# Two stacked feed-forward blocks in split fp32r: a correction product moved to 64-row array tiles, and the up projection in batches of four chunks

## Chip, cores and metric

The kernel runs on one core of a Trainium2 chip. The metric is the time of one execution on the device in microseconds; the profile and trace are of one execution taken by the hardware profiler. Line numbers (L221) are those of the kernel before.

## What is computed

A causal filter of seven taps over the sequence (its weights are a softmax over the taps, one set for each of 8 heads), then two feed-forward blocks one after the other, on 16384 tokens of 192 features, with 2048 hidden features:

```python
def _moe_ref(x, w_in, w_out):
    h = x @ w_in
    r = np.maximum(h, 0.0)
    g = r * r
    return (g @ w_out).astype(np.float32)

def _moe2_ref(x, w_in, w_out):
    h = x @ w_in
    g = np.maximum(0.01 * h, h)
    return (g @ w_out).astype(np.float32)

def reference(**kwargs):
    ...
    attn_out = _attn_ref(**attn_kwargs)      # the filter
    x = attn_out.reshape(B * S, D)
    x = _moe_ref(x=x, **moe_kwargs)
    return _moe2_ref(x=x, **moe2_kwargs)
```

## The kernel before

**Tiles and phases.** The tokens are cut into 32 tiles of 512, with features on partitions and tokens along the free dimension. Block A (the first, squared ReLU) and block B (the second, leaky ReLU) of a tile are each a phase of 16 chunks; a chunk is 128 of the 2048 hidden features. The phases follow each other as A0, A1, B0, A2, B1, A3, ..., A31, B30, B31: 64 in all, 62 of them inside or next to a loop over t of two phases each. `source` says which of the two input buffers a phase reads, `sums` which pair of PSUM banks it writes.

**Split precision.** Every product is made of fp32r matmuls (fp32 data rounded to fewer bits) of a rounded high part and a low part, the remainder. 192 features are 128 plus a rest of 64. The rest's input tile `in_rest` holds the high part on partitions 0 to 63 and the low part on 64 to 127, and the weights `win_rest_hi` and `win_rest_lo` hold the same 64 rows twice, so that one matmul of 128 rows makes the products with both halves.

**A chunk on TensorE.** `up` (L206 to L223) makes the chunk's hidden sum in one of four PSUM banks `h_ps` with five matmuls of 128 x 128 weights and 512 columns, L218 to L222; L221 is `win_rest_lo` times `in_rest`, that is, low weights of the rest times its high and its low input. `down` (L225 to L241) makes five more, L236 to L241, into the output sums. `phase` (L243) writes the order out: up of chunk c + 3 (LAG), then down of chunk c; at the end of a phase the ups are those of the next phase (`then`). Before an up TensorE waits for the act of the chunk four earlier (L217), for chunk 0 also for the input's splits (L214, L215).

**The other engines, per chunk.** ScalarE takes the hidden sum out of PSUM (`activate`, L290, act, two buffers), VectorE squares it or applies the leaky ReLU (`nonlinear`, L452 and L454, g, four buffers), ScalarE rounds it to g_hi (`round_hi`, L298) and VectorE subtracts to get g_lo (`rounded_off`, L459), four buffers each. In both engines' order, L331 to L340 and L472 to L481, the second step of chunk c - 1 follows the first step of chunk c; side work is hung behind a chunk by a dictionary from chunk number to work:

```python
            with sc.Fori(0, tiles - 2) as t:
                n0 = 2 * CHUNKS * t + 2 * CHUNKS
                phase(B, n0, {3: lambda: leave_psum(A, n0, t + 1),
                              13: lambda: split_hi(A, t + 2, n0)})
                phase(A, n0 + CHUNKS, {3: lambda: leave_psum(B, n0 + CHUNKS, t),
                                       6: lambda: split_hi(B, t + 1, n0 + CHUNKS)})
```

**Side work.** `leave_psum` (ScalarE, L324 and L329) and `add_rest` (VectorE, L469) take a phase's output sums out of PSUM. `split_hi` (ScalarE, L310 and L313) and `split_lo` (VectorE, L439 and L442) make the input parts of a coming phase. `conv_tap` (VectorE, L427 and L431) is the filter: 14 operations in each B phase for the tile two ahead. At the start ScalarE and GpSimd (`split_weights_hi`, L381 to L389) split the weights in eight quarters, while phase 0 runs. TensorE starts with 20 matmuls for warming up (L257). SyncE loads x and stores the output (`load_x`, `store_out`) once a tile.

Of the kernel before, what the change touches and what calls it, by code (L numbers as in the profile page):

```python
# [29 lines left out]
P = 128  # L30
TILE = 512
LAG = 3
RING = LAG + 1
# [5 lines left out]
def build(nc, x, taps, w_in, w_out, out):  # L39
# [8 lines left out]
    assert width == TAPS - 1 + TILE and 2 * REST == P and CHUNKS % RING == 0 and tiles >= 4  # L48

    with ExitStack() as ctx:  # L50
# [40 lines left out]
        in_rest = [sb(f"in_rest{i}", [P, TILE], F32R) for i in range(2)]  # L91

        act = sb("act", [P, ACT_RING, TILE])
        g = sb("g", [P, RING, TILE])
        g_hi = sb("g_hi", [P, RING, TILE], F32R)
        g_lo = sb("g_lo", [P, RING, TILE], F32R)

# [4 lines left out]
        h_ps = [psum(f"h_ps{i}") for i in range(RING)]  # L102
# [101 lines left out]
        @block.tensor  # L204
        def _(pe):
            def up(m, c, n, tile, first=False, last=False):  # L206

                f = slice(c * P, (c + 1) * P)
                h = h_ps[c % RING][:, :]
                i, before = source(m, tile, last)  # L210
                if first and c % QC == 0:
                    pe.wait_ge(w_lo_ready, 4 * (c // QC) + 2)
                if c == 0:
                    pe.wait_ge(in_hi_ready[i], 2 * before + 2)  # L214
                    pe.wait_ge(in_lo_ready[i], 2 * before + 2)  # L215
                if c >= RING or not first_phase(n, c):
                    pe.wait_ge(act_ready, n - RING + 1)  # L217
                nc.tensor.matmul(h, win_lo[m][:, f], in_hi[i][:, :], start=True, stop=False)  # L218
                nc.tensor.matmul(h, win_hi[m][:, f], in_hi[i][:, :], start=False, stop=False)  # L219
                nc.tensor.matmul(h, win_hi[m][:, f], in_lo[i][:, :], start=False, stop=False)  # L220
                nc.tensor.matmul(h, win_rest_lo[m][:, f], in_rest[i][:, :], start=False, stop=False)  # L221
                nc.tensor.matmul(h, win_rest_hi[m][:, f], in_rest[i][:, :], start=False,  # L222
                                 stop=True).then_inc(h_ready, 1)  # L223

            def down(m, c, n, tile, first=False, last=False):  # L225

                w_hi, w_rest, w_lo = (wout[m][:, c, k * P:(k + 1) * P] for k in range(3))
                hi, lo = g_hi[:, c % RING, :], g_lo[:, c % RING, :]
# [29 lines left out]
            for c in range(LAG):  # L258
                up(A, c, c, 0, first=True)
            phase(A, 0, 0, lambda c, n: up(A, c, n, 1), first=True)  # L260
            phase(A, CHUNKS, 1, lambda c, n: (pe.wait_ge(w_lo_ready, 8 * QUARTERS),
                                              up(B, c, n, 0)))
            with pe.Fori(0, tiles - 2) as t:
                n0 = 2 * CHUNKS * t + 2 * CHUNKS
                phase(B, n0, t, lambda c, n: up(A, c, n, t + 2))
                phase(A, n0 + CHUNKS, t + 2, lambda c, n: up(B, c, n, t + 1))
            n0 = 2 * CHUNKS * (tiles - 1)
            phase(B, n0, tiles - 2, lambda c, n: up(B, c, n, tiles - 1, last=True))
            phase(B, n0 + CHUNKS, tiles - 1, last=True)
# [3 lines left out]
        def _(sc):  # L273
# [11 lines left out]
            def activate(m, c, n):  # L285

                sc.wait_ge(h_ready, n + 1)
                if c >= ACT_RING or not first_phase(n, c):
                    sc.wait_ge(g_ready, n - ACT_RING + 1)
                nc.scalar.activation(act[:, c % ACT_RING, :], h_ps[c % RING][:, :],  # L290
                                     ACT.Relu if m == A else ACT.Copy).then_inc(act_ready, 1)

            def round_hi(c, n):

                sc.wait_ge(g_ready, n + 1)
                if c >= RING or not first_phase(n, c):
                    sc.wait_ge(down_done, n - RING + 1)
                nc.scalar.activation(g_hi[:, c % RING, :], g[:, c % RING, :], ACT.Copy).then_inc(g_hi_ready, 1)  # L298

            def split_hi(m, tile, left=None, last=False):  # L300

                main, rest = (conv, conv_rest) if m == A else (y[A], y_rest[A])
                i, _ = source(m, tile, last)
                if left is not None:
                    sc.wait_ge(h_ready, left)
                if m == A:
                    sc.wait_ge(conv_step[0], TAPS * tile + TAPS)
                else:
                    sc.wait_ge(y_ready[A], 2 * tile + 2)
                nc.scalar.activation(in_hi[i][:, :], main[:, :], ACT.Copy).then_inc(in_hi_ready[i], 1)  # L310
# [20 lines left out]
            def phase(m, n0, side):  # L331

                for c in range(CHUNKS):
# [5 lines left out]
                    if c in side:  # L339
# [15 lines left out]
            phase(A, CHUNKS, {3: lambda: leave_psum(A, CHUNKS, 0),  # L355
                              4: lambda: split_weights_hi(6), 7: lambda: split_weights_hi(7),
                              12: lambda: split_hi(B, 0, CHUNKS)})
# [7 lines left out]
            phase(B, n0, {3: lambda: leave_psum(A, n0, tiles - 1),  # L365
                          8: lambda: split_hi(B, tiles - 1, n0, last=True)})
            phase(B, n0 + CHUNKS, {3: lambda: leave_psum(B, n0 + CHUNKS, tiles - 2)})
# [26 lines left out]
        def _(ve):  # L394
# [39 lines left out]
            def split_lo(m, tile, last=False):  # L434
# [3 lines left out]
                ve.wait_ge(in_hi_ready[i], 2 * before + 1)  # L438
                nc.vector.tensor_tensor(in_lo[i][:, :], main[:, :], in_hi[i][:, :].bitcast(F32),  # L439
                                        ALU.subtract).then_inc(in_lo_ready[i], 1)  # L440
                ve.wait_ge(in_hi_ready[i], 2 * before + 2)
# [3 lines left out]
            def nonlinear(m, c, n):  # L445

                ve.wait_ge(act_ready, n + 1)
                if c >= RING or not first_phase(n, c):
                    ve.wait_ge(g_lo_ready, n - RING + 1)
                a, out_g = act[:, c % ACT_RING, :], g[:, c % RING, :]  # L450
# [5 lines left out]
            def rounded_off(c, n):  # L456

                ve.wait_ge(g_hi_ready, n + 1)
                nc.vector.tensor_tensor(g_lo[:, c % RING, :], g[:, c % RING, :], g_hi[:, c % RING, :].bitcast(F32),  # L459
                                        ALU.subtract).then_inc(g_lo_ready, 1)  # L460
# [37 lines left out]
            phase(A, CHUNKS, {3: [lambda: add_rest(A, 0)], 12: [lambda: split_lo(B, 0)]})  # L498
            with ve.Fori(0, tiles - 2) as t:
                n0 = 2 * CHUNKS * t + 2 * CHUNKS  # L500
                side = convolve(t + 2, [0, 1, 2, 2, 4, 4, 5, 6, 7, 8, 9, 10, 11, 12])
                side[3] = [lambda: add_rest(A, t + 1)]
                side[13] = [lambda: split_lo(A, t + 2)]
                phase(B, n0, side)
                phase(A, n0 + CHUNKS, {3: [lambda: add_rest(B, t)],
                                       7: [lambda: split_lo(B, t + 1)]})
            n0 = 2 * CHUNKS * (tiles - 1)
            phase(B, n0, {3: [lambda: add_rest(A, tiles - 1)],
                          9: [lambda: split_lo(B, tiles - 1, last=True)]})
            phase(B, n0 + CHUNKS, {3: [lambda: add_rest(B, tiles - 2)]})  # L510
# [34 lines left out]
```

## Time and profile before

| | |
|---|---|
| time, median of 3 runs | 2366.13 us (2363.89 to 2367.49) |
| the profiled execution: its own time, from the first to the last instruction (span) | 2360.8 us |
| median less span (what lies around the span) | 5.3 us |
| matmuls, and weight loads | 10260 each |
| HBM traffic | 20.08 MB read, 12.58 MB written |

Of the profiled execution the trace has no other time than its span. Busy time of TensorE counts a matmul from issue to its modelled end; matmuls overlap, so the groups of one line can't be added up to the engine's busy time. PE is the matmul side of TensorE, PEld its weight loads, DVE VectorE, ACT ScalarE, POOL GpSimd, SP SyncE. Idle time of an engine that isn't the bottleneck costs nothing.

### The profile page before, as it was taken

Reading aid. Unit: us, or ns where it says so; the run is one execution under the profiler, and the core shown is the slowest. Engines: PE = TensorE matmul, PEld = TensorE weight load, DVE = VectorE, ACT = ScalarE, POOL = GpSimd, SP = SyncE. Lnnn points to the kernel's source line nnn. Section 1 sums busy time; section 2 is a strip of 40 time slices with the busy share of each in tenths; the row PEclk is TensorE's granted clock in tenths of the full one; section 3 lists DMA queues with packets and bytes.
Section 4 is the critical chain, followed back from the end, with each engine's and each line's share of the span. In section 5 each row is a group of like instructions: output and inputs, shape, how many; then the busy total and the mean of one; then the engine's idle time right before and its main releaser. Section 6 shows DMA issues by size and latency. Waiting matters only on the chain.

```text
span 2360.8 us, 33130 instructions
## 1 busy us (share of the span) xinstructions
PE 2334.7 (99%) x10260; PEld 1928.3 (82%) x10260; DVE 1741.3 (74%) x2697; ACT 1297.4 (55%) x2331; POOL 59.7 (3%) x36
## 2 busy tenths in 40 slices
PE   6999999999999999999999999999999999999999
PEld 4788888888888888888888888888888888888887
DVE  8777777677777777777777767777777777777765
ACT  5555555555555555555555555555555555555554
POOL 7200000000000000000000000000000000000000
PEclk9999999999999999999999999999999999999999
DMA  3100000000000000000000000000000000000000
GB/s 107 39 14 13 0 13 13 13 13 10 4 13 13 13 13 0 13 13 13 13 0 13 13 13 13 13 0 13 13 13 13 0 13 13 13 13 4 10 7 14
DMA packets 21152, 32.86 MB, mean 14 GB/s; under 512 B 2705, under 2 KB 6801, under 8 KB 21137
## 3 DMA queue, kind: packets, MB, share of 16 engines
q1 hardware_dynamic: 20992, 32.66, 4.7%
q8 instruction: 8, 0.13, 0.0%
q14 instruction: 8, 0.06, 0.0%
q10 hardware_dynamic: 144, 0.01, 0.0%
HBM read 20.08 MB, written 12.58 MB: 14 GB/s over the span
## 4 chain that ended last, share of the span: by engine, by line
PE 96%; DVE 1%; issue 1%; ACT 0%; DMA 0%; POOL 0%; SPq 0%; ACTq 0%
PE y_rest_ps L239 10%; PE y_ps L241 10%; PE y_ps L240 10%; PE y_ps L236 10%; PE y_rest_ps L237 10%; PE h_ps L222 10%; PE h_ps L221 10%; PE h_ps L220 10%; PE h_ps L219 10%; PE h_ps L218 10%; DVE g_lo L459 0%; DMA stage_out<-w_out_a 0%; DVE g L452 0%; DVE conv_rest L431 0%; POOL win_lo L381 0%
## 5 line engine op out<-in xcount | busy, mean ns | idle before, releaser
L290 ACT ACTIVATE act<-h_ps 128x512 f32<-128x512 f32 x1024 | 612.3, 598 | 1022.9 <-PE h_ps L222 1015.9
L459 DVE TENSOR_TENSOR g_lo<-g,g_hi 128x512 fp32r<-128x512 f32 x1024 | 706.5, 690 | 0.1
L452 DVE TENSOR_TENSOR g<-act 128x512 f32<-128x512 f32 x512 | 362.8, 709 | 425.9 <-ACT act L290 424.9
L298 ACT ACTIVATE g_hi<-g 128x512 fp32r<-128x512 f32 x1024 | 638.0, 623 | 18.0 <-DVE g L452 17.8
L454 DVE SCALAR_TENSOR_TENSOR g<-act 128x512 f32<-128x512 f32 x512 | 353.1, 690 | 182.7 <-ACT act L290 179.9
L239 PE MATMUL y_rest_ps<-g_lo,wout 128*128 128x512 f32 x1024 | 399.8, 390 | 9.7 <-DVE g_lo L459 9.7
L218 PE MATMUL h_ps<-in_hi,win_lo 128*128 128x512 f32 x1024 | 399.0, 390 | 1.0 <-DVE in_rest L442 1.0
L236 PE MATMUL y_ps<-g_hi,wout 128*128 128x512 f32 x1024 | 398.7, 389 | 0.8 <-ACT g_hi L298 0.8
L241 PE MATMUL y_ps<-g_hi,wout 128*128 128x512 f32 x1024 | 398.9, 390 | 0.0
L221 PE MATMUL h_ps<-in_rest,win_rest_lo 128*128 128x512 f32 x1024 | 398.9, 390 | 0.0
L220 PE MATMUL h_ps<-in_lo,win_hi 128*128 128x512 f32 x1024 | 398.8, 390 | 0.0
L219 PE MATMUL h_ps<-in_hi,win_hi 128*128 128x512 f32 x1024 | 398.8, 389 | 0.0
L240 PE MATMUL y_ps<-g_lo,wout 128*128 128x512 f32 x1024 | 398.7, 389 | 0.0
L222 PE MATMUL h_ps<-in_rest,win_rest_hi 128*128 128x512 f32 x1024 | 398.7, 389 | 0.0
L237 PE MATMUL y_rest_ps<-g_hi,wout 128*128 128x512 f32 x1024 | 398.6, 389 | 0.0
L239 PEld LDWEIGHTS y_rest_ps<-g_lo,wout 128*128 128x128 f32 x1024 | 192.4, 188 | 53.8 <-DVE g_lo L459 14.2
L218 PEld LDWEIGHTS h_ps<-in_hi,win_lo 128*128 128x128 f32 x1024 | 192.5, 188 | 41.4 <-POOL wout L387 1.4
L236 PEld LDWEIGHTS y_ps<-g_hi,wout 128*128 128x128 f32 x1024 | 192.4, 188 | 41.2 <-ACT g_hi L298 1.2
L220 PEld LDWEIGHTS h_ps<-in_lo,win_hi 128*128 128x128 f32 x1024 | 192.5, 188 | 40.2
L222 PEld LDWEIGHTS h_ps<-in_rest,win_rest_hi 128*128 128x128 f32 x1024 | 192.5, 188 | 40.1
L221 PEld LDWEIGHTS h_ps<-in_rest,win_rest_lo 128*128 128x128 f32 x1024 | 192.4, 188 | 40.0
L237 PEld LDWEIGHTS y_rest_ps<-g_hi,wout 128*128 128x128 f32 x1024 | 192.4, 188 | 40.0
(41 smaller groups left out, 1276.5 us busy)
## 6 DMA issues: line engine op xcount, KB each, us to landing
x_raw<-x_tiles SPq DMA_DIRECT2D x32, 259.0 KB, 2.9
out_tiles<-y SPq DMA_DIRECT2D x32, 256.0 KB, 2.0
x_raw_rest<-x_tiles SPq DMA_DIRECT2D x32, 129.5 KB, 2.9
out_tiles<-y_rest SPq DMA_DIRECT2D x32, 128.0 KB, 2.3
stage_out<-w_out_a SPq DMA_DIRECT2D x4, 384.0 KB, 5.0
stage_out<-w_out_b SPq DMA_DIRECT2D x4, 384.0 KB, 4.2
stage_in<-w_in_a SPq DMA_DIRECT2D x4, 256.0 KB, 3.5
stage_rest<-w_in_a SPq DMA_DIRECT2D x8, 128.0 KB, 3.8
```

The source lines that it names most:

```text
L218: nc.tensor.matmul(h, win_lo[m][:, f], in_hi[i][:, :], start=True, stop=False)
L219: nc.tensor.matmul(h, win_hi[m][:, f], in_hi[i][:, :], start=False, stop=False)
L220: nc.tensor.matmul(h, win_hi[m][:, f], in_lo[i][:, :], start=False, stop=False)
L221: nc.tensor.matmul(h, win_rest_lo[m][:, f], in_rest[i][:, :], start=False, stop=False)
L222: nc.tensor.matmul(h, win_rest_hi[m][:, f], in_rest[i][:, :], start=False, stop=True).then_inc(h_ready, 1)
L236: nc.tensor.matmul(main, w_lo, hi, start=begin, stop=False)
L237: nc.tensor.matmul(rest, w_rest, hi, start=begin, stop=False)
L239: nc.tensor.matmul(rest, w_rest, lo, start=False, stop=end)
L240: nc.tensor.matmul(main, w_hi, lo, start=False, stop=False)
L241: nc.tensor.matmul(main, w_hi, hi, start=False, stop=end).then_inc(down_done, 1)
L298: nc.scalar.activation(g_hi[:, c % RING, :], g[:, c % RING, :], ACT.Copy).then_inc(g_hi_ready, 1)
L459: nc.vector.tensor_tensor(g_lo[:, c % RING, :], g[:, c % RING, :], g_hi[:, c % RING, :].bitcast(F32), ALU.subtract).then_inc(g_lo_ready, 1)
```

## The change

The product of the rest's low weights (L221) is now made only with the high input, not with the low input as well, as a matmul of 64 rows: for even chunks on partitions 0 to 63, for odd chunks on 64 to 127, with a copy of the high input there (`in_rest_low`, a second ScalarE copy in `split_hi`; its semaphore counts three a tile instead of two). The up projection is issued in batches of four chunks: first the four 64-row matmuls, then for each chunk the four full ones; four downs follow. So TensorE's order is up of batch b + 1, then down of batch b. There is one wait for act a batch, for all chunks of the batch before. g has two buffers, g_hi and g_lo eight. `leave_psum` and `add_rest` move from behind chunk 3 to behind chunk 4, and three filter taps by a chunk. What is left out here are the renamed ring constants in other lines and the same edits at the first and last phases.

```diff
-LAG = 3
-RING = LAG + 1
+BATCH = 4
+G_RING = 2
+SPLIT_RING = 2 * BATCH
...
+        in_rest_low = [sb(f"in_rest_low{i}", [P, TILE], F32R) for i in range(2)]
...
-        g = sb("g", [P, RING, TILE])
-        g_hi = sb("g_hi", [P, RING, TILE], F32R)
-        g_lo = sb("g_lo", [P, RING, TILE], F32R)
+        g = sb("g", [P, G_RING, TILE])
+        g_hi = sb("g_hi", [P, SPLIT_RING, TILE], F32R)
+        g_lo = sb("g_lo", [P, SPLIT_RING, TILE], F32R)
...
-            def up(m, c, n, tile, first=False, last=False):
+            def up_batch(m, b, n0, tile, first=False, last=False):
...
-                if first and c % QC == 0:
-                    pe.wait_ge(w_lo_ready, 4 * (c // QC) + 2)
-                if c == 0:
-                    pe.wait_ge(in_hi_ready[i], 2 * before + 2)
+                if first:
+                    pe.wait_ge(w_lo_ready, 4 * b + 2)
+                if b == 0:
+                    pe.wait_ge(in_hi_ready[i], 3 * before + 3)
                     pe.wait_ge(in_lo_ready[i], 2 * before + 2)
-                if c >= RING or not first_phase(n, c):
-                    pe.wait_ge(act_ready, n - RING + 1)
-                nc.tensor.matmul(h, win_lo[m][:, f], in_hi[i][:, :], start=True, stop=False)
-                nc.tensor.matmul(h, win_hi[m][:, f], in_hi[i][:, :], start=False, stop=False)
-                nc.tensor.matmul(h, win_hi[m][:, f], in_lo[i][:, :], start=False, stop=False)
-                nc.tensor.matmul(h, win_rest_lo[m][:, f], in_rest[i][:, :], start=False, stop=False)
-                nc.tensor.matmul(h, win_rest_hi[m][:, f], in_rest[i][:, :], start=False,
-                                 stop=True).then_inc(h_ready, 1)
+                chunks = range(b * BATCH, (b + 1) * BATCH)
+                if not first_phase(n0, 0) or b:
+                    pe.wait_ge(act_ready, n0 + b * BATCH)
+                for c in chunks:
+                    f = slice(c * P, (c + 1) * P)
+                    h = h_ps[c % BATCH][:, :]
+                    if c % 2 == 0:
+                        nc.tensor.matmul(h, win_rest_lo[m][0:REST, f], in_rest[i][0:REST, :], start=True, stop=False)
+                    else:
+                        nc.tensor.matmul(h, win_rest_lo[m][REST:P, f], in_rest_low[i][REST:P, :], start=True,
+                                         stop=False)
+                for c in chunks:
+                    f = slice(c * P, (c + 1) * P)
+                    h = h_ps[c % BATCH][:, :]
+                    nc.tensor.matmul(h, win_rest_hi[m][:, f], in_rest[i][:, :], start=False, stop=False)
+                    nc.tensor.matmul(h, win_lo[m][:, f], in_hi[i][:, :], start=False, stop=False)
+                    nc.tensor.matmul(h, win_hi[m][:, f], in_hi[i][:, :], start=False, stop=False)
+                    nc.tensor.matmul(h, win_hi[m][:, f], in_lo[i][:, :], start=False, stop=True).then_inc(h_ready, 1)
...
-                for c in range(CHUNKS):
-                    ahead = c + LAG
-                    if ahead < CHUNKS:
-                        up(m, ahead, n0 + ahead, tile, first, last)
+                for b in range(BATCHES):
+                    if b + 1 < BATCHES:
+                        up_batch(m, b + 1, n0, tile, first, last)
                     elif then:
-                        then(ahead - CHUNKS, n0 + ahead)
-                    down(m, c, n0 + c, tile, first, last)
+                        then(n0 + CHUNKS)
+                    for c in range(b * BATCH, (b + 1) * BATCH):
+                        down(m, c, n0 + c, tile, first, last)
...
                 nc.scalar.activation(in_rest[i][0:REST, :], rest[:, :], ACT.Copy).then_inc(in_hi_ready[i], 1)
+                nc.scalar.activation(in_rest_low[i][REST:P, :], rest[:, :], ACT.Copy).then_inc(in_hi_ready[i], 1)
...
-                phase(B, n0, {3: lambda: leave_psum(A, n0, t + 1),
+                phase(B, n0, {4: lambda: leave_psum(A, n0, t + 1),
                               13: lambda: split_hi(A, t + 2, n0)})
-                phase(A, n0 + CHUNKS, {3: lambda: leave_psum(B, n0 + CHUNKS, t),
+                phase(A, n0 + CHUNKS, {4: lambda: leave_psum(B, n0 + CHUNKS, t),
                                        6: lambda: split_hi(B, t + 1, n0 + CHUNKS)})
...
-                if c >= RING or not first_phase(n, c):
-                    ve.wait_ge(g_lo_ready, n - RING + 1)
-                a, out_g = act[:, c % ACT_RING, :], g[:, c % RING, :]
+                if c >= G_RING or not first_phase(n, c):
+                    ve.wait_ge(g_lo_ready, n - G_RING + 1)
+                a, out_g = act[:, c % ACT_RING, :], g[:, c % G_RING, :]
...
-                side = convolve(t + 2, [0, 1, 2, 2, 4, 4, 5, 6, 7, 8, 9, 10, 11, 12])
-                side[3] = [lambda: add_rest(A, t + 1)]
+                side = convolve(t + 2, [0, 1, 2, 3, 3, 5, 5, 6, 7, 8, 9, 10, 11, 12])
+                side[4] = [lambda: add_rest(A, t + 1)]
```

## Rows read from the trace of the kernel before

**Rows 1.** The page: the span, and busy time of each engine.
```profile
span 2360.8 us, 33130 instructions
...
PE 2334.7 (99%) x10260; PEld 1928.3 (82%) x10260; DVE 1741.3 (74%) x2697; ACT 1297.4 (55%) x2331; POOL 59.7 (3%) x36
```

**Rows 2.** The page: the chain that ended last, by engine and by line.
```profile
PE 96%; DVE 1%; issue 1%; ACT 0%; DMA 0%; POOL 0%; SPq 0%; ACTq 0%
PE y_rest_ps L239 10%; PE y_ps L241 10%; PE y_ps L240 10%; PE y_ps L236 10%; PE y_rest_ps L237 10%; PE h_ps L222 10%; PE h_ps L221 10%; PE h_ps L220 10%; PE h_ps L219 10%; PE h_ps L218 10%; DVE g_lo L459 0%; DMA stage_out<-w_out_a 0%; DVE g
```

**Rows 3.** Waits of TensorE (total us, times, longest us).
```profile
PE y_ps L257 <- ACT win_hi L280: 10.1, 1, 10.1
PE y_rest_ps L239 <- DVE g_lo L459: 9.7, 7, 3.6
PE h_ps L218 <- DVE in_rest L442: 1.0, 1, 1.0
PE y_ps L236 <- ACT g_hi L298: 0.8, 1, 0.8
```

**Rows 4.** Windows: busy us and count by engine, granted clock, DMA share, GB/s.
```profile
core 0: us, PE busy (x) PEld busy (x) DVE busy (x) ACT busy (x) POOL busy (x), PEclk, DMA share, GB/s
...
18.00:54.30 36.30, 31.70 (x129) 23.45 (x130) 30.70 (x36) 21.51 (x38) 30.24 (x15) 1.00 0.37 102
54.30:71.00 16.70, 10.99 (x34) 8.11 (x33) 14.30 (x13) 5.09 (x9) 10.14 (x7) 0.80 0.47 131
...
100.00:2320.00 2220.00, 2220.00 (x9796) 1838.24 (x9795) 1638.13 (x2563) 1224.28 (x2202) 0.00 (x0) 1.00 0.04 11
```

**Rows 5.** Timeline of the steady state: start us, duration us, engine, line, operation.
```profile
2337.85 0.39 PE L222 MATMUL h_ps<-in_rest,win_rest_hi 128*128 128x512 f32 x1
2337.85 0.19 PEld L236 LDWEIGHTS y_ps<-g_hi,wout 128*128 128x128 f32 x1
2338.07 0.39 PE L236 MATMUL y_ps<-g_hi,wout 128*128 128x512 f32 x1
2338.08 0.19 PEld L237 LDWEIGHTS y_rest_ps<-g_hi,wout 128*128 128x128 f32 x1
2338.27 0.60 ACT L290 ACTIVATE act<-h_ps 128x512 f32<-128x512 f32 x1 [1.15 <-PE h_ps L222]
2338.30 0.39 PE L237 MATMUL y_rest_ps<-g_hi,wout 128*128 128x512 f32 x1
...
2340.34 0.39 PE L236 MATMUL y_ps<-g_hi,wout 128*128 128x512 f32 x1
```

**Rows 6.** Timeline of phase 0: TensorE after an idle wait.
```profile
22.79 0.39 PE L237 MATMUL y_rest_ps<-g_hi,wout 128*128 128x512 f32 x1
...
24.29 0.19 PEld L239 LDWEIGHTS y_rest_ps<-g_lo,wout 128*128 128x128 f32 x1 [1.54 <-DVE g_lo L459]
24.29 0.50 PE L239 MATMUL y_rest_ps<-g_lo,wout 128*128 128x512 f32 x1 [1.12 <-DVE g_lo L459]
24.40 0.19 PEld L240 LDWEIGHTS y_ps<-g_lo,wout 128*128 128x128 f32 x1
...
24.63 0.40 PE L240 MATMUL y_ps<-g_lo,wout 128*128 128x512 f32 x1
```

**Rows 7.** Timeline of ScalarE where it splits an input.
```profile
1005.97 0.62 ACT L298 ACTIVATE g_hi<-g 128x512 fp32r<-128x512 f32 x1
1006.49 0.62 ACT L310 ACTIVATE in_hi<-conv 128x512 fp32r<-128x512 f32 x1
1007.01 0.62 ACT L313 ACTIVATE in_rest<-conv_rest 64x512 fp32r<-64x512 f32 x1
1007.74 0.60 ACT L290 ACTIVATE act<-h_ps 128x512 f32<-128x512 f32 x1
```

**Rows 8.** Window of one phase of block B, which holds the filter's operations.
```profile
1045.00:1081.30 36.30, 36.30 (x162) 30.06 (x161) 30.75 (x50) 20.05 (x37) 0.00 (x0) 1.00 0.00 0
```

**Rows 9.** Timeline of VectorE in the same phase.
```profile
1054.40 0.69 DVE L459 TENSOR_TENSOR g_lo<-g,g_hi 128x512 fp32r<-128x512 f32 x1
1055.01 0.47 DVE L427 TENSOR_SCALAR conv_rest<-x_raw_rest,tap_w 64x512 f32<-64x512 f32 x1
1055.40 0.74 DVE L431 SCALAR_TENSOR_TENSOR conv<-x_raw,tap_w,conv 128x512 f32<-128x512 f32 x1
1056.07 0.68 DVE L454 SCALAR_TENSOR_TENSOR g<-act 128x512 f32<-128x512 f32 x1
```

More of the change, by code:

```diff
@@ L47, in build @@
     QC = CHUNKS // QUARTERS
-    assert width == TAPS - 1 + TILE and 2 * REST == P and CHUNKS % RING == 0 and tiles >= 4
+    BATCHES = CHUNKS // BATCH
+    assert width == TAPS - 1 + TILE and 2 * REST == P and QC == BATCH and CHUNKS % SPLIT_RING == 0 and tiles >= 4
     with ExitStack() as ctx:
@@ L100, in build @@
         y_rest_lo = [sb(f"y_rest_lo{m}", [REST, TILE]) for m in (A, B)]
-        h_ps = [psum(f"h_ps{i}") for i in range(RING)]
+        h_ps = [psum(f"h_ps{i}") for i in range(BATCH)]
         y_ps = [psum(f"y_ps{m}") for m in (A, B)]
@@ L205, in _ @@
         def _(pe):
-            def up(m, c, n, tile, first=False, last=False):
-                f = slice(c * P, (c + 1) * P)
-                h = h_ps[c % RING][:, :]
+            def up_batch(m, b, n0, tile, first=False, last=False):
                 i, before = source(m, tile, last)
-                if first and c % QC == 0:
-                    pe.wait_ge(w_lo_ready, 4 * (c // QC) + 2)
-                if c == 0:
-                    pe.wait_ge(in_hi_ready[i], 2 * before + 2)
+                if first:
+                    pe.wait_ge(w_lo_ready, 4 * b + 2)
+                if b == 0:
+                    pe.wait_ge(in_hi_ready[i], 3 * before + 3)
@@ L225, in down @@
             def down(m, c, n, tile, first=False, last=False):
                 w_hi, w_rest, w_lo = (wout[m][:, c, k * P:(k + 1) * P] for k in range(3))
-                hi, lo = g_hi[:, c % RING, :], g_lo[:, c % RING, :]
+                hi, lo = g_hi[:, c % SPLIT_RING, :], g_lo[:, c % SPLIT_RING, :]
                 main, rest = sums(m, tile, last)
@@ L257, in _ @@
                 nc.tensor.matmul(y_ps[A][:, :], win_hi[A][:, 0:P], win_hi[A][:, 0:QC * P], start=True, stop=True)
[L258 to L262, printed above, removed]
+            up_batch(A, 0, 0, 0, first=True)
+            phase(A, 0, 0, lambda n: up_batch(A, 0, n, 1), first=True)
+            phase(A, CHUNKS, 1, lambda n: (pe.wait_ge(w_lo_ready, 8 * QUARTERS),
+                                           up_batch(B, 0, n, 0)))
             with pe.Fori(0, tiles - 2) as t:
                 n0 = 2 * CHUNKS * t + 2 * CHUNKS
-                phase(B, n0, t, lambda c, n: up(A, c, n, t + 2))
-                phase(A, n0 + CHUNKS, t + 2, lambda c, n: up(B, c, n, t + 1))
+                phase(B, n0, t, lambda n: up_batch(A, 0, n, t + 2))
+                phase(A, n0 + CHUNKS, t + 2, lambda n: up_batch(B, 0, n, t + 1))
             n0 = 2 * CHUNKS * (tiles - 1)
-            phase(B, n0, tiles - 2, lambda c, n: up(B, c, n, tiles - 1, last=True))
+            phase(B, n0, tiles - 2, lambda n: up_batch(B, 0, n, tiles - 1, last=True))
             phase(B, n0 + CHUNKS, tiles - 1, last=True)
@@ L289, in activate @@
                     sc.wait_ge(g_ready, n - ACT_RING + 1)
-                nc.scalar.activation(act[:, c % ACT_RING, :], h_ps[c % RING][:, :],
+                nc.scalar.activation(act[:, c % ACT_RING, :], h_ps[c % BATCH][:, :],
                                      ACT.Relu if m == A else ACT.Copy).then_inc(act_ready, 1)
@@ L295, in round_hi @@
                 sc.wait_ge(g_ready, n + 1)
-                if c >= RING or not first_phase(n, c):
-                    sc.wait_ge(down_done, n - RING + 1)
-                nc.scalar.activation(g_hi[:, c % RING, :], g[:, c % RING, :], ACT.Copy).then_inc(g_hi_ready, 1)
+                if c >= SPLIT_RING or not first_phase(n, c):
+                    sc.wait_ge(down_done, n - SPLIT_RING + 1)
+                nc.scalar.activation(g_hi[:, c % SPLIT_RING, :], g[:, c % G_RING, :], ACT.Copy).then_inc(g_hi_ready, 1)
             def split_hi(m, tile, left=None, last=False):
@@ L354, in _ @@
                          12: lambda: split_hi(A, 1)})
-            phase(A, CHUNKS, {3: lambda: leave_psum(A, CHUNKS, 0),
-                              4: lambda: split_weights_hi(6), 7: lambda: split_weights_hi(7),
+            phase(A, CHUNKS, {4: lambda: leave_psum(A, CHUNKS, 0),
+                              5: lambda: split_weights_hi(6), 8: lambda: split_weights_hi(7),
                               12: lambda: split_hi(B, 0, CHUNKS)})
@@ L359, in _ @@
                 n0 = 2 * CHUNKS * t + 2 * CHUNKS
-                phase(B, n0, {3: lambda: leave_psum(A, n0, t + 1),
+                phase(B, n0, {4: lambda: leave_psum(A, n0, t + 1),
                               13: lambda: split_hi(A, t + 2, n0)})
-                phase(A, n0 + CHUNKS, {3: lambda: leave_psum(B, n0 + CHUNKS, t),
+                phase(A, n0 + CHUNKS, {4: lambda: leave_psum(B, n0 + CHUNKS, t),
                                        6: lambda: split_hi(B, t + 1, n0 + CHUNKS)})
             n0 = 2 * CHUNKS * (tiles - 1)
-            phase(B, n0, {3: lambda: leave_psum(A, n0, tiles - 1),
+            phase(B, n0, {4: lambda: leave_psum(A, n0, tiles - 1),
                           8: lambda: split_hi(B, tiles - 1, n0, last=True)})
-            phase(B, n0 + CHUNKS, {3: lambda: leave_psum(B, n0 + CHUNKS, tiles - 2)})
+            phase(B, n0 + CHUNKS, {4: lambda: leave_psum(B, n0 + CHUNKS, tiles - 2)})
             round_hi(CHUNKS - 1, n0 + 2 * CHUNKS - 1)
@@ L437, in split_lo @@
                 i, before = source(m, tile, last)
-                ve.wait_ge(in_hi_ready[i], 2 * before + 1)
+                ve.wait_ge(in_hi_ready[i], 3 * before + 1)
                 nc.vector.tensor_tensor(in_lo[i][:, :], main[:, :], in_hi[i][:, :].bitcast(F32),
                                         ALU.subtract).then_inc(in_lo_ready[i], 1)
-                ve.wait_ge(in_hi_ready[i], 2 * before + 2)
+                ve.wait_ge(in_hi_ready[i], 3 * before + 2)
                 nc.vector.tensor_tensor(in_rest[i][REST:P, :], rest[:, :], in_rest[i][0:REST, :].bitcast(F32),
@@ L447, in nonlinear @@
                 ve.wait_ge(act_ready, n + 1)
-                if c >= RING or not first_phase(n, c):
-                    ve.wait_ge(g_lo_ready, n - RING + 1)
-                a, out_g = act[:, c % ACT_RING, :], g[:, c % RING, :]
+                if c >= G_RING or not first_phase(n, c):
+                    ve.wait_ge(g_lo_ready, n - G_RING + 1)
+                a, out_g = act[:, c % ACT_RING, :], g[:, c % G_RING, :]
                 if m == A:
@@ L458, in rounded_off @@
                 ve.wait_ge(g_hi_ready, n + 1)
-                nc.vector.tensor_tensor(g_lo[:, c % RING, :], g[:, c % RING, :], g_hi[:, c % RING, :].bitcast(F32),
+                nc.vector.tensor_tensor(g_lo[:, c % SPLIT_RING, :], g[:, c % G_RING, :],
+                                        g_hi[:, c % SPLIT_RING, :].bitcast(F32),
                                         ALU.subtract).then_inc(g_lo_ready, 1)
@@ L497, in _ @@
             phase(A, 0, side)
-            phase(A, CHUNKS, {3: [lambda: add_rest(A, 0)], 12: [lambda: split_lo(B, 0)]})
+            phase(A, CHUNKS, {4: [lambda: add_rest(A, 0)], 12: [lambda: split_lo(B, 0)]})
             with ve.Fori(0, tiles - 2) as t:
                 n0 = 2 * CHUNKS * t + 2 * CHUNKS
-                side = convolve(t + 2, [0, 1, 2, 2, 4, 4, 5, 6, 7, 8, 9, 10, 11, 12])
-                side[3] = [lambda: add_rest(A, t + 1)]
+                side = convolve(t + 2, [0, 1, 2, 3, 3, 5, 5, 6, 7, 8, 9, 10, 11, 12])
+                side[4] = [lambda: add_rest(A, t + 1)]
                 side[13] = [lambda: split_lo(A, t + 2)]
                 phase(B, n0, side)
-                phase(A, n0 + CHUNKS, {3: [lambda: add_rest(B, t)],
+                phase(A, n0 + CHUNKS, {4: [lambda: add_rest(B, t)],
                                        7: [lambda: split_lo(B, t + 1)]})
             n0 = 2 * CHUNKS * (tiles - 1)
-            phase(B, n0, {3: [lambda: add_rest(A, tiles - 1)],
+            phase(B, n0, {4: [lambda: add_rest(A, tiles - 1)],
                           9: [lambda: split_lo(B, tiles - 1, last=True)]})
-            phase(B, n0 + CHUNKS, {3: [lambda: add_rest(B, tiles - 2)]})
+            phase(B, n0 + CHUNKS, {4: [lambda: add_rest(B, tiles - 2)]})
             rounded_off(CHUNKS - 1, n0 + 2 * CHUNKS - 1)
```

## The prediction

> **What bounds the kernel now.** I read the page first: of a span of 2360.8 us TensorE is busy in 2334.7, VectorE in 1741.3, ScalarE in 1297.4 [rows 1]. The chain that ended last is 96% TensorE, in ten equal shares, one for each matmul line of a chunk [rows 2]. TensorE's waits come to 21.6 us in all, 10 of them before the first matmul [rows 3]. The windows say where the rest lies: from 100 to 2320 us TensorE has no idle time and the clock is 1.00 (2.4 GHz), while between 18 and 71 us it has some 10 us of idle time and a stretch at clock 0.80 [rows 4]. So there are two regimes. Phase 0 (16 chunks of tile 0) is held up by VectorE and the weight splits; the 63 phases after it are pure matmul cadence.
>
> The cadence: L236 starts at 2338.07 and again at 2340.34, ten matmuls later, which is 226.7 ns each [rows 5]; 2220.00 us over 9796 recorded matmuls gives 226.6 [rows 4]. The 389 ns that a record shows are latency: each matmul starts 227 ns after the one before, and its weight load starts together with the one before it [rows 5]. A phase is 160 x 0.2267 = 36.27 us, and 63 phases are 2285 us of the span. A part that saves less than TensorE's time saves nothing here, and one that adds TensorE time is paid in full.
>
> **What the change removes.** Matmuls are not fewer: ten a chunk before and after. In each batch of four chunks the four L221 matmuls (128 rows) become four of 64 rows, even chunks on rows 0 to 63, odd ones on 64 to 127, in different PSUM banks. If two run side by side, four slots of 0.907 us become two of 0.453. There are 16 x 64 / 4 = 256 batches; I count 252, since phase 0 is not bound by TensorE, so the most to gain is 252 x 0.453 = 114.2 us.
>
> **What it adds on TensorE.** The array goes from 128-row to 64-row tiles and back once per batch. Nothing in the trace shows such a switch, nor two matmuls at once; all groups are 128*128. Let X be the time of the four small matmuls with both switches. The change breaks even at X = 0.907, and each 0.1 us of X is 25.2 us.
>
> Lower end of a switch: nothing, X = 0.453. Not below, since all four still stream 512 columns on two row halves. Upper end: the array empties, and then the next weights load with no cover. Emptying: a matmul that started at 2337.85 is over by 389 ns, and ScalarE, which waited for its result, starts 0.42 us after its start [rows 5]; the next matmul, at 227 ns, would be held by 389 - 227 = 162 ns. Weights uncovered: after an idle wait L239's load and matmul are both recorded at 24.29, the matmul 0.50 us long instead of 0.39, and the next load starts at 24.40 [rows 6]; so 0.11 us. Upper end 0.27 us a switch.
>
> I take 0.16 us a switch. Two readings lead there: emptying alone with the next weights loaded beneath it (162 ns), or a short emptying, since part of the 389 ns is latency that the next matmul has as well, with the weight load (0.11) in the open. X = 0.453 + 0.324 = 0.777, a gain of 0.130 a batch, 32.7 us over 252.
>
> Start of the second of a pair: its weights can't be loaded earlier than the first one's, so it could start 0.11 us later [rows 6], once a batch; lower end nothing. I take nothing, as it is small beside the switch, and keep 0.11 x 252 = 28 us for the range. The Trainium skill (TensorE: Matmul & The Clock Gate, Measured speedup vs the span model) has matmuls of different row tiles start about 4 ns apart; by that the sum would change by some 2 us. No row here shows it.
>
> **What it adds elsewhere.** One more ScalarE copy per half-tile, in_rest_low: 64 x 0.52 us, the spacing of the two copies beside it (1006.49, 1007.01) [rows 7]. ScalarE is busy 55% [rows 1]; in that spot it has the act of the next chunk behind it, already released when it starts at 1007.74 [rows 7]. TensorE's wait for the input (now three increments) sits ahead of the next half's batch, after it are that batch and four down chunks. Last in line: VectorE's two subtractions and the act of chunk 15. I count from the end of batch 3's up part. Chunk 12's sum is there at -2.7 us (3 x 4 slots earlier), its act at -1.9. VectorE then does g, a g_lo and the last tap, to 0.0; g of 13, a g_lo, in_lo and in_rest (2 x 0.61 + 2 x 0.7) to 2.6. ScalarE has its three copies done at 3 x 0.52 = 1.6, and act 14, a g_hi and act 15 at 3.3. TensorE asks after four down chunks, at 20 x 0.2267 = 4.53. So 1.2 us to spare and a cost of nothing. If that cover is gone, each 0.1 us of lateness in the 31 phases of this kind costs 3 us.
>
> VectorE: g has two buffers instead of four, g_hi and g_lo eight. In a phase with the convolution it is busy 30.75 of 36.30 us [rows 8]. The shortest phase the change could give is 152 x 0.2267 = 34.5 us, so it keeps 3.7 us of room. Its burst: four chunks at 1.89 us (two ops 0.61 apart, a tap 0.67) [rows 9] are 7.6 us in a batch period of at least 38 x 0.2267 = 8.61. The wait of a batch is for the act of the last chunk of the one before; that act needs only g of two chunks earlier, is done some 1.9 us after the up part ends, and TensorE asks at 4.53. The moved drains and taps (chunk 3 to 4) have a whole phase as deadline. No DMA is moved; SyncE's stores wait for the same result of ScalarE, one chunk (2.3 us) later, with a phase of room. Nothing for all of these.
>
> Phase 0: eight up chunks now come before the first down. VectorE's work there is the same, so I take no change, within -7 (its four batches gain too) and +8 us (another stretch at the low clock like the one before 71 us [rows 4]). The end: after the last up come eight down chunks instead of four, the same total. Nothing.
>
> **Sum.** Against the profiled execution: 2360.8 - 32.7 = 2328.1. The median of the runs is 2366.1, 5.3 us above the span, which I take as constant: 2333.4 us, 1.4% faster.
>
> **Rivals.**
> *Switches nearly free.* X between 0.453 and 0.63: 2252 to 2297. For it: the array never loses a nanosecond between differing operands now [rows 5]. Against: no row has a change of tile size. 0.24.
>
> *The switches cost more than the pairs save (slower).* Every switch empties the array and only then loads weights: X = 0.453 + 2 x 0.27 = 0.997 and the time 2366.1 + 0.090 x 252 = 2389; with the late start within a pair X = 1.11 and 2417. It decides from a switch of 0.227 us, one full slot. For it: both prices stand in rows, and a weight load after idle is seen uncovered [rows 6]. Against: both ends assume that nothing overlaps. 0.26. The Trainium skill (TensorEngine Tiling (Array Packing), Key Properties) states that changing the tiling mode drains TensorE; by that rule in its full form the change loses. No row here shows a switch, so it only speaks for this rival over the one before.
>
> *No overlap at all (the change doesn't do what it says).* Four small matmuls still take four slots, X = 0.907 + 0.32 to 0.54: 2448 to 2503. For it: every weight load runs as one stream with the matmuls in order. Against: the halves share no rows and no bank. 0.07.
>
> *A new wait eats the gain.* Input or act of a batch late by 0.5 to 1 us in each of the 31 phases with the convolution: +16 to +31 on 2333, so 2349 to 2364, TensorE with idle time ahead of the first small matmul. Against: the 1.2 us worked out above. 0.06.
>
> **How the numbers follow.** Forecast (a switch of 0.1 to 0.21 us, 2300 to 2358) 0.37. Runs of this kernel lie within 2363.9 to 2367.5, so 0.2% (4.7 us) is what can be told from no change. Faster: 0.24 + 0.37 + 0.05 of the wait case, less 0.02 that fall close to no change = 0.64. Slower: 0.26 + 0.07 less 0.01 = 0.32. Same: the 0.04 left. The range takes in the free switch (2252) and the full one with the late pair (2417), leaving out the serial case and the fringes. The likeliest case alone has 2300 to 2358.
>
> **What would show it.** Right: outside the batch's head the cadence is still 227 ns and the clock 1.00; the small matmuls start in pairs, and from the last matmul ahead of them to the first behind them it is 0.227 + X with X near 0.78; the period of four chunks falls from 9.07 to about 8.94 us; VectorE's and ScalarE's busy times stay. Wrong: X over 0.907; pairs that start 227 ns apart; TensorE idle ahead of a batch with act, in_rest_low or in_rest as releaser; or g waits on VectorE that reach TensorE.

## The result and the profile after

The changed kernel takes 2359.97 us (median of 20 runs, 2358.59 to 2366.05) against 2363.47 us of the kernel before (median of 20, 2361.75 to 2367.71). The ratio is 0.9984, with a 95% interval of 0.9978 to 0.9991. The interval leaves out 1, so the changed kernel is faster by 0.16%; that is less than the bound of 0.2% used above and counts as no change, where 2333 us was forecast. The profiled execution has a span of 2358.4 us, 2.4 less than before.

The page of the changed kernel, the parts that answer to [rows 1, 2]:

```profile
span 2358.4 us, 33190 instructions
...
PE 2330.7 (99%) x10260; PEld 1795.8 (76%) x10260; DVE 1724.1 (73%) x2697; ACT 1313.4 (56%) x2395; POOL 53.0 (2%) x36
...
PE 97%; DVE 1%; DMA 0%; issue 0%; POOL 0%; ACT 0%; SPq 0%; ACTq 0%
```

TensorE is still the whole of the chain. The four small matmuls are as many records as before, so the busy time says little of what they take. Neither VectorE nor ScalarE has become a bound: in the window of the changed kernel that answers to [rows 4], TensorE has no idle time and the clock is 1.00.

```profile
100.00:2320.00 2220.00, 2220.00 (x9810) 1711.44 (x9809) 1625.29 (x2570) 1243.69 (x2272) 0.00 (x0) 1.00 0.04 11
```

"No idle time" hides the answer here, because a matmul's record goes on for 389 ns while its slot is 227. One has to look at starts. The timeline of TensorE at the head of a batch, matmuls and weight loads, in the changed kernel:

```profile
1045.71 0.49 PE L224 MATMUL h_ps<-in_rest,win_rest_lo 64*128 64x512 f32 x1
...
1054.44 0.39 PE L252 MATMUL y_ps<-g_hi,wout 128*128 128x512 f32 x1
1054.76 0.18 PEld L224 LDWEIGHTS h_ps<-in_rest,win_rest_lo 64*128 64x128 f32 x1 [0.35 <-issue]
1054.76 0.49 PE L224 MATMUL h_ps<-in_rest,win_rest_lo 64*128 64x512 f32 x1
1054.76 0.18 PEld L226 LDWEIGHTS h_ps<-in_rest_low,win_rest_lo 64*128 64x128 f32 x1
1054.77 0.49 PE L226 MATMUL h_ps<-in_rest_low,win_rest_lo 64*128 64x512 f32 x1
1054.87 0.19 PEld L224 LDWEIGHTS h_ps<-in_rest,win_rest_lo 64*128 64x128 f32 x1
...
1055.10 0.39 PE L224 MATMUL h_ps<-in_rest,win_rest_lo 64*128 64x512 f32 x1
1055.10 0.39 PE L226 MATMUL h_ps<-in_rest_low,win_rest_lo 64*128 64x512 f32 x1
...
1055.42 0.19 PEld L231 LDWEIGHTS h_ps<-in_rest,win_rest_hi 128*128 128x128 f32 x1 [0.36 <-issue]
1055.42 0.50 PE L231 MATMUL h_ps<-in_rest,win_rest_hi 128*128 128x512 f32 x1
...
1055.76 0.39 PE L232 MATMUL h_ps<-in_hi,win_lo 128*128 128x512 f32 x1
...
1055.99 0.39 PE L233 MATMUL h_ps<-in_hi,win_hi 128*128 128x512 f32 x1
...
1057.15 0.39 PE L234 MATMUL h_ps<-in_lo,win_hi 128*128 128x512 f32 x1
```

What the reader is to see, in order. The small matmuls start in pairs, 0.00 to 0.01 us apart, and the second pair 0.23 us after the first begins to stream: side by side works. At each end of the stretch the usual 0.227 us is broken. Going in, the weights are not loaded at 1054.44, beside the matmul ahead, as they are everywhere else [rows 5], but at 1054.76, 0.32 us after that matmul's start; the matmul that belongs to them shows 0.49 us instead of 0.39, so it streams from about 1054.87. Going out, the same: 1055.10, then 1055.42, then 0.11 us of weight load. Each switch is 0.32 + 0.11 - 0.227 = 0.20 us. From 1054.44 to 1055.76 it is 1.32 us; two of the slots in it belong to full matmuls, so X = 1.32 - 0.453 = 0.87 us.

And there is a third piece. From 1055.76 to 1057.15 are six matmuls, 0.232 us each instead of 0.2267: 0.03 us more before the cadence is back. With it the price of the four is 0.90 us, against 0.907 us before. From one batch's head to the next is 1054.76 - 1045.71 = 9.05 us, against 9.07.

### The profile page after: what moved, and what is told of

It reads as the page before. It is cut to its first block, busy times and chain, and to the rows that moved or that the text cites. A ratio compares the mean times of both kernels' runs of the same rounds, so it can differ in the third digit from the quotient of the medians.

```text
span 2358.4 us, 33190 instructions
## 1 busy us (share of the span) xinstructions
PE 2330.7 (99%) x10260; PEld 1795.8 (76%) x10260; DVE 1724.1 (73%) x2697; ACT 1313.4 (56%) x2395; POOL 53.0 (2%) x36
## 4 chain that ended last, share of the span: by engine, by line
PE 97%; DVE 1%; DMA 0%; issue 0%; POOL 0%; ACT 0%; SPq 0%; ACTq 0%
PE h_ps L231 12%; PE h_ps L232 10%; PE h_ps L234 10%; PE h_ps L233 10%; PE y_rest_ps L250 10%; PE y_ps L251 10%; PE y_ps L247 10%; PE y_rest_ps L248 10%; PE y_ps L252 10%; PE h_ps L224 7%; DMA stage_out<-w_out_a 0%; DVE g L463 0%; DVE g_lo L470 0%; DVE conv L442 0%; POOL win_lo L392 0%
## 5 line engine op out<-in xcount | busy, mean ns | idle before, releaser
L308 ACT ACTIVATE g_hi<-g 128x512 fp32r<-128x512 f32 x1024 | 645.4, 630 | 184.3 <-DVE g L465 107.1
L231 PE MATMUL h_ps<-in_rest,win_rest_hi 128*128 128x512 f32 x1024 | 428.8, 419 | 0.0
L233 PEld LDWEIGHTS h_ps<-in_hi,win_hi 128*128 128x128 f32 x1024 | 193.1, 189 | 42.5
L252 PEld LDWEIGHTS y_ps<-g_hi,wout 128*128 128x128 f32 x1024 | 192.3, 188 | 39.9
L251 PEld LDWEIGHTS y_ps<-g_lo,wout 128*128 128x128 f32 x1024 | 192.3, 188 | 39.9
L247 PEld LDWEIGHTS y_ps<-g_hi,wout 128*128 128x128 f32 x1024 | 192.3, 188 | 39.9
```

The lines of the kernel that those rows point to most:

```text
L308: nc.scalar.activation(g_hi[:, c % SPLIT_RING, :], g[:, c % G_RING, :], ACT.Copy).then_inc(g_hi_ready, 1)
```

## The experiments

Two theories stood against each other. **A**: a stretch on 64-row tiles has a fixed price of 0.43 us (two switches of 0.20, the slower restart of 0.03), which eats the 0.453 that two pairs save (a pair is two small matmuls side by side in one slot). **B**: the switches are cheap and the batch order or the rings lose what is missing. The other rivals are named with their runs. e2, e3, e4, e6 and e8 were run once each; their differences, 51 us and more, stand against the 6 us by which runs of the kernel before differ.

**e1_full_rows.** The four small matmuls back on 128 rows; order, batches, rings and the additional copy stay.

```diff
-                    if c % 2 == 0:
-                        nc.tensor.matmul(h, win_rest_lo[m][0:REST, f], in_rest[i][0:REST, :], start=True, stop=False)
-                    else:
-                        nc.tensor.matmul(h, win_rest_lo[m][REST:P, f], in_rest_low[i][REST:P, :], start=True,
-                                         stop=False)
+                    nc.tensor.matmul(h, win_rest_lo[m][:, f], in_rest[i][:, :], start=True, stop=False)
```

> The changed kernel with its four small matmuls of a batch back on full 128-row tiles (no change of tile size, order and batches kept). Theory A (a stretch on 64-row tiles has a fixed price of 0.43 us a batch: two switches of 0.20 and a slower restart of 0.03; it eats the 0.453 that the pairs save): the cadence is 226.7 ns throughout, 9.07 us for four chunks, the time 2363 to 2367 us. Rival B (the switches are cheap, the batch order or the smaller rings cost what is missing): about 2360 + 100 = 2460 us, since the order stays and the saving goes.

Measured: 2364.88 us, ratio to the kernel before 0.9999 (0.9990 to 1.0008). Its timeline at a batch's head:

```profile
1047.94 0.39 PE L248 MATMUL y_ps<-g_hi,wout 128*128 128x512 f32 x1
1048.17 1.07 PE L223 MATMUL h_ps<-in_rest,win_rest_lo 128*128 128x512 f32 x4
1049.07 0.39 PE L227 MATMUL h_ps<-in_rest,win_rest_hi 128*128 128x512 f32 x1
```

The line with x4 holds four matmuls; from 1048.17 to 1049.07 are 0.90 us, four plain slots. So the whole of the rearrangement costs nothing measurable (2364.88 us, with 2364.16 for the kernel before measured beside it), and B has fallen. Its span, 2362.8 us, is 2.0 above that of before at the same cadence, so in these two executions the loss lies outside the steady state; the medians differ by 0.7 us only.

**e2_same_rows.** Both kinds of chunk on rows 0 to 63, so no two small matmuls can be side by side.

```diff
-                    if c % 2 == 0:
-                        nc.tensor.matmul(h, win_rest_lo[m][0:REST, f], in_rest[i][0:REST, :], start=True, stop=False)
-                    else:
-                        nc.tensor.matmul(h, win_rest_lo[m][REST:P, f], in_rest_low[i][REST:P, :], start=True,
-                                         stop=False)
+                    nc.tensor.matmul(h, win_rest_lo[m][0:REST, f], in_rest[i][0:REST, :], start=True, stop=False)
```

> The changed kernel with all four small matmuls on rows 0 to 63, so none can be side by side. Theory A (pairs really overlap): four slots instead of two, +0.453 x 256 = +116, about 2476 us, the small matmuls 227 ns apart. Rival C (the pairs of equal start are only how the records look, and the four take as long anyway): 2360 us.

Measured: 2480.62 us, 121 more than the changed kernel. The stretch in its timeline:

```profile
1039.48 0.39 PE L248 MATMUL y_ps<-g_hi,wout 128*128 128x512 f32 x1
1039.80 1.20 PE L223 MATMUL h_ps<-in_rest,win_rest_lo 64*128 64x512 f32 x4
1040.92 0.50 PE L227 MATMUL h_ps<-in_rest,win_rest_hi 128*128 128x512 f32 x1
1041.27 0.40 PE L228 MATMUL h_ps<-in_hi,win_lo 128*128 128x512 f32 x1
```

From 1039.48 to 1041.27 are 1.79 us, 0.47 more than the 1.32 of the changed kernel: two more slots (0.453) and 0.02. The saving by pairs is real, and the same two switches stand at both ends (0.32 us in).

**e3_two_stretches.** The stretch is cut in two: a pair, its eight full matmuls, the other pair, its eight.

```diff
-                for c in chunks:
+                for pair in (chunks[:2], chunks[2:]):
+                    for c in pair:
...
-                for c in chunks:
+                    for c in pair:
```

> The changed kernel with each batch cut in two: pair, its eight full matmuls, pair, its eight full ones; four changes of tile size a batch instead of two. Theory A: +0.43 x 256 = +110, about 2470 us. Rival B (cheap switches): within 10 us of 2360.

Measured: 2466.07 us, 106 more than the changed kernel, 0.41 us for each additional stretch. The second stretch of a batch:

```profile
1045.86 0.39 PE L235 MATMUL h_ps<-in_lo,win_hi 128*128 128x512 f32 x1
1046.18 0.50 PE L225 MATMUL h_ps<-in_rest,win_rest_lo 64*128 64x512 f32 x1
...
1046.61 0.50 PE L232 MATMUL h_ps<-in_rest,win_rest_hi 128*128 128x512 f32 x1
1046.95 0.40 PE L233 MATMUL h_ps<-in_hi,win_lo 128*128 128x512 f32 x1
```

The 0.32 us stands at its head again, here between two up matmuls. The same matmuls in the same tile sizes, with two more switches, cost what A says.

**e5_six_six_four.** If the price is by stretch and the saving by pair, longer batches must win. The output sums get one pair of PSUM banks instead of two, which frees two banks for hidden sums; after phase 0 the batches are of 6, 6 and 4 chunks.

```diff
+H_BANKS = 6
...
+    FIRST = [(0, 4), (4, 4), (8, 4), (12, 4)]
+    LATER = [(0, 6), (6, 6), (12, 4)]
...
-        h_ps = [psum(f"h_ps{i}") for i in range(BATCH)]
-        y_ps = [psum(f"y_ps{m}") for m in (A, B)]
-        y_rest_ps = [psum(f"y_rest_ps{m}") for m in (A, B)]
+        h_ps = [psum(f"h_ps{i}") for i in range(H_BANKS)]
+        y_ps = psum("y_ps")
+        y_rest_ps = psum("y_rest_ps")
...
-                return (y_ready[A], 2 * tile + 2) if last else (y_ready[B], 2 * tile + 2)
-            return None if isinstance(tile, int) and tile <= 1 else (y_ready[A], 2 * tile)
+                return (y_ready[B], 2 * tile + 2) if last else (y_ready[A], 2 * tile + 4)
+            if isinstance(tile, int):
+                return None if tile == 0 else (y_ready[A], 2)
+            return y_ready[B], 2 * tile
...
-                phase(B, n0, {4: lambda: leave_psum(A, n0, t + 1),
+                phase(B, n0, LATER, {6: lambda: leave_psum(A, n0, t + 1),
```

> Batches of 6, 6 and 4 chunks after phase 0 (six PSUM banks for hidden sums, one pair of banks for the output sums, emptied behind chunk 6). Theory A: a region of n small matmuls gains n/2 x 0.227 - 0.43, so 0.25 for six and 0.025 for four, 0.53 us a phase instead of 0.10: 63 x 0.43 = 27 us below the changed kernel, about 2333 us. Rival D (longer batches and single sums bring waits for act or for the emptied sums that eat it): above 2350 us, TensorE with idle time at the head of a batch or at a phase's first down.

Measured: 2333.97 us (4 runs), ratio to the kernel before 0.9867 (0.9852 to 0.9883): 1.3% faster than the kernel before and 1.1% faster than the changed one. A batch of six and a batch of four in its timeline:

```profile
1048.40 0.39 PE L258 MATMUL y_ps<-g_hi,wout 128*128 128x512 f32 x1
1048.72 0.49 PE L230 MATMUL h_ps<-in_rest,win_rest_lo 64*128 64x512 f32 x1
...
1049.05 0.39 PE L230 MATMUL h_ps<-in_rest,win_rest_lo 64*128 64x512 f32 x1
...
1049.29 0.39 PE L230 MATMUL h_ps<-in_rest,win_rest_lo 64*128 64x512 f32 x1
...
1049.94 0.40 PE L238 MATMUL h_ps<-in_hi,win_lo 128*128 128x512 f32 x1
...
1061.75 0.39 PE L258 MATMUL y_ps<-g_hi,wout 128*128 128x512 f32 x1
...
1063.07 0.39 PE L238 MATMUL h_ps<-in_hi,win_lo 128*128 128x512 f32 x1
```

Three pairs take 1.54 us from the matmul ahead to the second behind, two pairs 1.32: 0.22 for another pair, which does the work of 0.453. Less the two full slots, the six take 1.09 us where six plain slots are 1.36; with 0.03 for the restart a batch of six gains 0.24 us. The waits that rival D feared are absent in the steady state: in the window from 100 to 2300 us TensorE has no idle time.

```profile
100.00:2300.00 2200.00, 2200.00 (x9843) 1726.70 (x9842) 1620.41 (x2576) 1252.83 (x2277) 0.00 (x0) 1.00 0.04 11
```

**e8_emptied_full.** The kernel e1_full_rows, all on full tiles, with the array emptied once a batch by a wait for TensorE's own last matmul.

```diff
                     pe.wait_ge(act_ready, n0 + b * BATCH)
+                if not first_phase(n0, 0) or b > 1:
+                    pe.wait_ge(down_done, n0 + (b - 1) * BATCH)
```

> All matmuls on full tiles as in e1_full_rows, but TensorE waits ahead of each batch for its own last matmul: the array is emptied once a batch without any change of tile size. Theory A (a switch is an emptying plus an uncovered weight load plus a slow restart, nothing of its own): the gap from the last matmul to the next is the 0.39 to 0.45 us that a result takes to be seen plus 0.11 for the weights, the six or so matmuls after it run at 231 to 235 ns instead of 227, together 0.03 us; 0.30 to 0.36 us a batch, +77 to +92, 2440 to 2457 us. Rival E (the slow restart belongs to the change of tile size): the same gap, but 226.7 ns right behind it.

Measured: 2464.90 us, above what A gave (2440 to 2457). Its timeline, with weight loads:

```profile
1042.29 0.39 PE L250 MATMUL y_ps<-g_hi,wout 128*128 128x512 f32 x1
1042.79 0.76 PEld L225 LDWEIGHTS h_ps<-in_rest,win_rest_lo 128*128 128x128 f32 x4 [0.54 <-issue]
...
1043.83 0.39 PE L229 MATMUL h_ps<-in_rest,win_rest_hi 128*128 128x512 f32 x1
```

The load starts 0.50 us after the matmul ahead, where I expected up to 0.45: that is longer than the 0.42 us after which ScalarE starts on TensorE's result [rows 5], and it is why the time missed the upper end. What the run was for came out clear: with 0.11 us of weight load the first matmul streams from 1042.90, and the four of them last until 1043.83, 0.232 us each. The slow restart is there without any change of tile size, and rival E has fallen. A change of tile size costs less than this wait: 0.32 us instead of 0.50.

**e6_one_pair.** Only chunks 0 and 1 of each batch on half tiles.

```diff
-                    if c % 2 == 0:
+                    if c % BATCH >= 2:
+                        nc.tensor.matmul(h, win_rest_lo[m][:, f], in_rest[i][:, :], start=True, stop=False)
+                    elif c % 2 == 0:
```

> The changed kernel, but only chunks 0 and 1 of a batch have 64-row matmuls; 2 and 3 make theirs on full tiles. Theory A: a pair saves 0.227 and costs 0.43, +0.20 x 256 = +52 on 2364, about 2415 us. Rival F (the price grows with what is in the stretch rather than being fixed): between 2360 and 2380 us.

Measured: 2417.28 us, 51 above the kernel before, which took 2366.33 beside it. So one pair loses 0.20 us a batch, two gain 0.01, three gain 0.24: the three points lie close to one line, and a stretch breaks even at about four small matmuls.

**e4_no_small.** The product of the rest's low weights and high input is left out altogether.

```diff
-                    if c % 2 == 0:
-                        nc.tensor.matmul(h, win_rest_lo[m][0:REST, f], in_rest[i][0:REST, :], start=True, stop=False)
...
-                for c in chunks:
...
-                    nc.tensor.matmul(h, win_rest_hi[m][:, f], in_rest[i][:, :], start=False, stop=False)
+                    nc.tensor.matmul(h, win_rest_hi[m][:, f], in_rest[i][:, :], start=True, stop=False)
```

> The changed kernel without the product of the rest's low weights and high input (four matmuls fewer a batch, no change of tile size; the output lacks this term). Theory A (TensorE alone sets the time): 36 slots of 0.2267 us a batch, 8.16 us instead of 9.05, 0.89 x 252 = 224 less, about 2136 us. Rival G (VectorE, busy 30.7 us in a phase with the filter against 32.6 of TensorE, would already bind): above 2160 us, with TensorE waits at the batches' heads.

Measured: 2139.22 us, 221 below the changed kernel. The window from 100 to 2000 us:

```profile
100.00:2000.00 1900.00, 1900.00 (x8383) 1573.08 (x8382) 1544.58 (x2447) 1187.04 (x2158) 0.00 (x0) 1.00 0.04 12
```

TensorE still has no idle time, with batches 0.9 us shorter than in the changed kernel. VectorE and ScalarE had room for far more than was asked of them, and rival G has fallen. 221 / 252 = 0.88 us is also a price of the four small matmuls taken without reading a timeline, beside the 0.90 read from it.

**e9_tiles_for_six_only.** The 6, 6, 4 order, with the batches of four on full tiles.

```diff
-                    if c % 2 == 0:
+                    if size == 4:
+                        nc.tensor.matmul(h, win_rest_lo[m][:, f], in_rest[i][:, :], start=True, stop=False)
+                    elif c % 2 == 0:
```

> The 6, 6, 4 order with 64-row tiles for the batches of six and full tiles for those of four. Theory A: a region of four gains 0.025 us, so giving it up costs 63 x 0.025 = 1.6 us: 2335 to 2337 us, the batches of four at exactly 36 + 4 slots. Rival (a region has further costs not seen at its edges): 2325 us or less.

Measured: 2334.37 us, ratio to before 0.9868 (0.9851 to 0.9884), against 0.9867 of e5_six_six_four. The 1.6 us that A gives between the two can't be told apart in so few runs; that four small matmuls on tiles are worth nothing, either way, is what it shows.

## Why the prediction was wrong

**The step that failed** is "I take 0.16 us a switch"; it measured 0.20, and a further term, the slower restart, measured 0.03 us a stretch and was not in the sum. The mechanism, its place and both of its parts were in the text, but as alternatives: emptying with the weights loaded beneath it (162 ns), or a short emptying with the weights in the open (0.11). The runs show a short emptying (0.32 - 0.227 = 0.09 us) and the weights in the open (0.11), added: 0.20. Twice 0.04 and rounding make X 0.87 instead of 0.777; with the restart it is 0.90. So the price of a batch's four was 0.12 us higher than the sum had it; times 252 that is 30 us, and the forecast gain was 32.7. The two readings that met at 0.16 looked like support for one number; each left out the piece that the other had. That the 0.32 us is the array emptying is the prediction's reading; the rows show when the next weights start, not what the array does until then.

**The rival that came out slower** had its switch at 0.27, because it took the whole 389 ns. The next weights start 0.32 us after the last matmul's start, so the last 0.07 us of that record is no obstacle. It named the deciding point, 0.227 us a switch; with its half of the restart a switch is 0.215. The result lies between the forecast and this rival, and that the range of 2252 to 2417 held it says little, as it took in both; but "no change" had a chance of only 0.04, though the sum was one of two nearly equal terms. A difference of 0.130 us from terms that are known to 0.1 each is no reason for so small a chance.

**The two rules cited.** The Trainium skill (TensorEngine Tiling (Array Packing), Key Properties) says that changing the tiling mode drains TensorE. By that rule every stretch pays twice; the trace agrees in kind, with 0.32 us from the start of the last matmul to the next weight load at each end, less than the 0.39 us of the modelled record. The Trainium skill (TensorE: Matmul & The Clock Gate, Measured speedup vs the span model) has matmuls of different row tiles start about 4 ns apart; the trace agrees, 0.00 to 0.01 us.

**The start of the second of a pair**, kept at up to 0.11 us for the range, was rightly taken as nothing: both loads start at 1054.76.

**What it adds elsewhere** held: no wait of TensorE in the steady state in the changed kernel, and none at batches of 8.16 us (e4_no_small). The filter stands in 30 phases of the loop and not in 31, which changes nothing as the term was nothing. Of the signs set down, the pairs and the clock came as written, and the cadence too from the seventh matmul behind the small ones on; X (0.87, not 0.78) and the period of a batch (9.05, not 8.94 us) did not. "Switches nearly free", "no overlap at all" and "a new wait" are each refuted, by the timeline, by e2_same_rows and by the windows.

**Phase 0** was taken as unchanged. TensorE waits there for acts three times, 5.3 us at 27.9, 5.0 us at 53.6 and 2.2 us at 66.4, where the kernel before waited for g_lo, 9.7 us in all [rows 3], and a stretch at the low clock that the prediction kept for its bounds did come: in the window from 18 us the granted clock is 0.90 where it was 1.00 [rows 4].

```profile
18.00:54.30 36.30, 26.00 (x105) 19.26 (x104) 29.13 (x32) 19.81 (x35) 28.78 (x18) 0.90 0.42 115
```

It costs little all the same. In the steady state 2220 us hold 9810 matmuls instead of 9796 [rows 4], 226.3 ns each instead of 226.6, some 3 us over 63 phases. The span is 2.4 us shorter, so about 1 us is lost outside it, within the bounds given. These are single executions, and the kernel before alone varies from 2361.75 to 2367.71 us, so 1 us is not resolved.

**The 5.3 us around the span**, taken as constant, came from the median of three runs. With twenty it is 2.7 us before (2363.47 less 2360.8) and 1.6 after (2359.97 less 2358.4). So the forecast stood some 3 us too high by this term, against the gain, and the miss in the gain (32.7 forecast, 3.5 by the medians) owes nothing to it.

## What to carry to other kernels

For matmuls like these (fp32r, 512 columns, granted clock 1.00), count a change of array tile size as 0.2 us each way plus a slow restart, 0.43 us a stretch, and lay it against 0.227 us for every pair: it pays from six small matmuls on. Each small matmul here opens the sum of a chunk in a PSUM bank of its own, so the number of free banks decides how long a stretch can be. No run here measured other widths or types. Where two readings of an unknown cost give the same figure by different parts, ask whether the parts can occur together before taking that as support. And when an engine shows no idle time, measure from start to start, as records of matmuls overlap what they cost.

## What the runs showed of the hardware that was not expected

Behind a change of tile size some six matmuls start 0.232 us apart instead of 0.2267 (1055.76 to 1057.15 above), and behind a mere wait too (four of them, 1042.90 to 1043.83 in e8_emptied_full). It was in the trace of before too: behind the idle wait of phase 0 L240 starts at 24.63 [rows 6], and the sixth matmul after it at 26.02, 0.232 us each.

```profile
26.02 0.39 PE L222 MATMUL h_ps<-in_rest,win_rest_hi 128*128 128x512 f32 x1
```

The granted clock is 1.00 in all three places, and what slows them stays open. And TensorE's wait for its own matmul, through a semaphore, has the next weights start 0.50 us after that matmul's start, 0.18 us later than a change of tile size does.
